# The state rows of a dense layer: from four narrow products to one wide product and a split one

### What does this kernel compute?

```python
x = attention(x, state)                 # 4 batches x (512 tokens + 32 states) x 512
h = x @ w_in                            # 512 -> 2048
x = (h - np.tanh(h)) @ w_out            # 2048 -> 512
# then eight experts, 512 -> 1024 -> 512, each weighted by a normalised gate
```

### What was edited?

The state rows leave the chain of chunks; `DC`, the chunks per quarter, falls from five to four, and a quarter begins with a batch of tokens. The state rows' `up` product now holds the rows stationary and moves all 512 hidden columns of the quarter, in step 1; the result is turned in step 3, split into high and low, and multiplied with the split second weights into one bank in step 4. The sum over the quarters is kept with the rows on the partitions (`sacc`) and turned once, in the last quarter. The pieces of m for batches 2 and 3 stand in steps 5 and 6 (before: steps 8 and 10 of 20, the first and third of the chunk `j == 2`), those for the next quarter in steps 12 and 14 of 16 (before: 16 and 18 of 20). The loads of the first weights are queued behind other inputs, and some copies of the attention stage change places.

```diff
-DC = 1 + B
+DC = B
+LATER_AT, NEXT_AT = (5, 6), (12, 14)
@@ sync: loads
-            load_x(1)
+            for b in range(2):
+                load_xT(b)
+                load_xn(b)
+            load_xT(2)
             for s in range(HF):
                 load_w1(0, s)
+            load_xn(2)
+            load_xT(3)
+            load_xn(3)
             for s in range(HF):
                 load_w2(0, s)
-            for b in range(2, B):
-                load_x(b)
@@ scalar: attention stage
-                if i - 1 in PIECES_AT:
-                    m_hi(0, *PIECES_AT[i - 1])
                 sread_copy(i)
                 if i + 1 < G:
                     probs2_T(i + 1)
+                if i - 1 in PIECES_AT:
+                    m_hi(0, *PIECES_AT[i - 1])
...
-                if i == HF:
-                    w2_hi(0, 0)
             state_tokens(G - 1)
+            w2_hi(0, 0)
@@ scalar: dense
+            def state_tanh(hb):
+                act.wait_ge(s_stu, hb + 1)
+                nc.scalar.activation(th[:], su_ps[:], ACT.Tanh).then_inc(s_sth, 1)
+            def state_hi(hb):
+                act.wait_ge(s_stT, hb + 1)
+                nc.scalar.copy(hst[:, 0], st_ps[:].rearrange("p (f n) -> p f n", f=HF)).then_inc(s_sthi, 1)
@@ vector: attention stage
                 if i - 1 in PIECES_AT:
+                    if i + 2 < G:
+                        reciprocal2(i + 2)
+                        shift1(i + 2)
                     m_lo(0, *PIECES_AT[i - 1])
@@ vector: dense
             def dense(hb, first=False, last=False):
                 for i in range(DS):
                     j, s = i // HF, i % HF
+                    if i == 5:
+                        state_sum(hb, first)
+                    hidden_dense(hb, i)
+                    if j >= 1 and s == 1:
                         dense_sum(hb, j - 1)
+                    if i == 0:
+                        w2_half_lo(hb, 1)
+                        w2_half_lo(hb, 2)
+                    if i == 1:
+                        w2_half_lo(hb, 3)
+                        state_less_tanh(hb)
+                    if i == 3:
+                        state_lo(hb)
-                    if j == 2 and s % 2 == 0 and not first:
-                        m_lo(hb, 1, s // 2)
-                    if j == 4 and s % 2 == 0 and not last:
-                        m_lo(hb + 1, 0, s // 2)
+                    if i in LATER_AT and not first:
+                        m_lo(hb, 1, LATER_AT.index(i))
+                    if i in NEXT_AT and not last:
+                        m_lo(hb + 1, 0, NEXT_AT.index(i))
@@ tensor
-                for k in range(KT):
-                    last = mm(hpsum[i % 2][:, 0:SB], st1[:, i, k, :], x_st[:, k, :], ...)
+            def state_up_dense(hb, first):
...
+                for k in range(KT):
+                    last = mm(su_ps[:], x_st[:, k, :], st1[:, 0:HF, k, :], start=(k == 0), stop=(k == KT - 1))
+            def state_turn_dense(hb):
+                pe.wait_ge(s_sg, hb + 1)
+                for s in range(HF):
+                    at = slice(s * P, (s + 1) * P)
+                    last = nc.tensor.transpose(st_ps[:, at], hs_s[:, at], ident[:])
+            def state_down_dense(hb):
+                pe.wait_ge(s_w2, hb * HF + HF)
+                pe.wait_ge(s_stlo, hb + 1)
+                for s in range(HF):
+                    mm(sd_ps[:], hst[:, 0, s, :], w2h[:, s, :], start=(s == 0), stop=False)
+                    mm(sd_ps[:], hst[:, 0, s, :], w2l[:, s, :], start=False, stop=False)
+                    last = mm(sd_ps[:], hst[:, 1, s, :], w2h[:, s, :], start=False, stop=(s == HF - 1))
+            def state_final_turn():
+                pe.wait_ge(s_sacc, DH)
+                for k in range(KT):
+                    at = slice(k * P, (k + 1) * P)
+                    last = nc.tensor.transpose(su_ps[:, at], sacc[:, at], ident[:])
@@ tensor: dense, one step
                     if i >= 2:
                         pe.wait_ge(s_hs, hb * DS + i - 1)
+                    up_batch(hb, i)
+                    if i == 1:
+                        state_up_dense(hb, first)
+                    if i == 3:
+                        state_turn_dense(hb)
+                    if (i == LATER_AT[0] and not first) or i == NEXT_AT[0]:
+                        pe.wait_ge(s_sacc, hb + 1)
+                    if i in LATER_AT and not first:
+                        m_ready(hb, 1, LATER_AT.index(i))
+                    if i in NEXT_AT and not last:
+                        m_ready(hb + 1, 0, NEXT_AT.index(i))
+                    if i == 2 * HF and last:
+                        state_final_turn()
                     if i >= 2:
                         down_dense(hb, i - 2)
+                    if i == 4:
+                        state_down_dense(hb)
+                    if i in LATER_AT and not first:
+                        m_piece(hb, 1, LATER_AT.index(i))
+                    if i in NEXT_AT and not last:
+                        m_piece(hb + 1, 0, NEXT_AT.index(i))
```

More of the change, by code:

```diff
@@ L17 @@
 DH = 2 * DENSE
-DC = 1 + B
+DC = B
 DS = DC * HF
-BS = DS - HF
 SB = B * NS
@@ L115, in build @@
         x_st = sb("state_tokens", [P, KT, SB])
-        h_st = sb("state_tokens_hidden", [P, NH, SB])
+        hst = sb("state_rows_hidden_T", [P, 2, HF, SB], f32r)
         share(end_e2, end)
@@ L167, in build @@
         reads = sb("state_reads", [P, G, D])
+        sacc = sb("state_rows_sum", [P, DM])
+        hs_s = sb("state_rows_hidden", [P, HF * P])
         share(end_sums, end_sums)
@@ L202, in build @@
         up_c, up_d = bank[4], bank[5]
+        su_ps = sd_ps = mpsum[0]
+        st_ps = mpsum[1]
         lgpsum = (bank[0], bank[2])
@@ L251, in build @@
         s_hs = sem("hidden_split")
+        s_stu = sem("state_rows_up_ready")
+        s_sth = sem("state_rows_tanh_ready")
+        s_sg = sem("state_rows_minus_tanh_ready")
+        s_stT = sem("state_rows_turned")
+        s_sthi = sem("state_rows_turned_hi_ready")
+        s_stlo = sem("state_rows_turned_split")
+        s_sdn = sem("state_rows_down_ready")
+        s_sacc = sem("state_rows_added")
+        s_sft = sem("state_rows_sum_turned")
+        s_sfin = sem("state_rows_final")
         s_acc0 = sem("acc_zeroed")
@@ L375, in chunk_final @@
         def chunk_final(c, k=KT):
-            return KT * (1 + (DH - 1) * DC + c + 1) + k
+            return KT * (1 + (DH - 1) * DC + c) + k
         def ups_done(c):
-            return (DH - 1) * DS + (c + 2) * HF
+            return (DH - 1) * DS + (c + 1) * HF
         @block.sync
@@ L387, in load_xT_group, with load_xT @@
                              xT_d[b, :, 2 * g:2 * g + 2]).then_inc(s_xT[2 * (b % 2) + g], 16)
-            def load_x(b):
+            def load_xT(b):
                 for g in range(2):
@@ L393, in load_x, with load_xn @@
                     load_xT_group(b, g)
+            def load_xn(b):
                 if b >= 2:
@@ L404, in _ @@
             sp.dma_start(sT[:], sT_d).then_inc(s_sT_in, 16)
-            load_xT_group(0, 0)
-            load_xT_group(0, 1)
-            sp.dma_start(xn[:, 0], xn_d[0]).then_inc(s_xn[0], 16)
-            load_x(1)
+            for b in range(2):
+                load_xT(b)
+                load_xn(b)
+            load_xT(2)
             for s in range(HF):
                 load_w1(0, s)
+            load_xn(2)
+            load_xT(3)
+            load_xn(3)
             for s in range(HF):
                 load_w2(0, s)
-            for b in range(2, B):
-                load_x(b)
-            with sp.Fori(0, DH - 1) as hb:
+            for hb in range(DH - 1):
                 sp.wait_ge(s_m, m_count(hb, 1, 1) + 1)
+                sp.wait_ge(s_stu, hb + 1)
                 for s in range(HF):
-                    sp.wait_ge(s_up, hb * DS + s + 1)
                     load_w1(hb + 1, s)
                 for s in range(HF):
-                    sp.wait_ge(s_up, hb * DS + s + 4)
+                    sp.wait_ge(s_w2, hb * HF + s + 1)
                     load_w2(hb + 1, s)
@@ L557, in _ @@
             w1_lo_of(0, 0, 1)
-            pool.wait_ge(s_xsh, 1)
-            minus(xsl[:].rearrange("p k n -> p (k n)"), acc[:, 2 * KT * S:2 * KT * S + KT * SB],
-                  xsh[:].rearrange("p k n -> p (k n)").bitcast(f32)).then_inc(s_xsl, 1)
             w2_lo_of(0, 0)
@@ L564, in _ @@
             w1_lo_of(0, 1, 1)
+            pool.wait_ge(s_xsh, 1)
+            minus(xsl[:].rearrange("p k n -> p (k n)"), acc[:, 2 * KT * S:2 * KT * S + KT * SB],
+                  xsh[:].rearrange("p k n -> p (k n)").bitcast(f32)).then_inc(s_xsl, 1)
             x_lo(0, X11)
@@ L696, in _ @@
                     exp1(i + 2)
-                if i == HF:
-                    w2_hi(0, 0)
             state_tokens(G - 1)
[L701 to L706, removed]
+            w2_hi(0, 0)
             def hidden_dense(hb, i):
[L710 to L713, removed]
+                n = hb * DS + i
+                act.wait_ge(s_up, n + 1)
```

(113 more changed lines are left out.)

### What does the profiler show before the change?

The page is one execution under the profiler, slowest core; times in us unless marked ns, Lnnn a source line. Parts: engine busy times, 40 slices in busy tenths (PEclk is TensorE's granted clock), DMA queues, the critical chain, the costliest instruction groups (busy, mean ns, idle before and its releaser), DMA issues.

```text
span 1774.5 us, 24194 instructions
## 1 busy us (share of the span) xinstructions
PE 1756.0 (99%) x8617; PEld 1437.8 (81%) x8617; DVE 1133.1 (64%) x1595; ACT 552.5 (31%) x854; POOL 741.7 (42%) x430
## 2 busy tenths in 40 slices
PE   7999999999999999999999999999999999999999
PEld 3887878778888888888888888888888888888887
DVE  6555555557866666666656667766666666666665
ACT  6333334532222223232222224223323223223231
POOL 3100001834444444444444456545545545545541
PEclk9999999999999999999999999999999999999999
DMA  6101020011111111111111111211111111111111
GB/s 244 48 1 48 0 83 1 1 37 36 48 48 48 48 47 47 35 42 40 47 47 47 47 47 47 101 48 48 47 54 64 47 47 47 47 59 59 47 47 59
DMA packets 26688, 89.29 MB, mean 50 GB/s; under 512 B 3088, under 2 KB 3088, under 8 KB 25872
## 3 DMA queue, kind: packets, MB, share of 16 engines
q1 hardware_dynamic: 26640, 88.63, 14.2%
HBM read 84.16 MB, written 4.46 MB: 50 GB/s over the span
## 4 chain that ended last, share of the span: by engine, by line
PE 97%; DVE 1%; DMA 1%; ACT 1%; issue 0%; POOL 0%; SPq 0%; POOLq 0%
PE bank L1417 13%; PE bank L1419 13%; PE bank L1418 13%; PE bank L1401 11%; PE bank L1402 11%; PE bank L1403 11%; PE bank L1363 3%; PE bank L1365 3%; PE bank L1364 3%; PE bank L1347 2%; PE bank L1349 2%; PE bank L1348 2%; DMA xT<-xT 1%; PE bank L1436 1%; PE bank L1336 1%; PE bank L1435 1%
## 5 line engine op out<-in xcount | busy, mean ns | idle before, releaser
L1089 DVE SCALAR_TENSOR_TENSOR yacc<-bank,gate_now,yacc 128x512 f32<-128x512 f32 x500 | 375.0, 750 | 248.6 <-PE bank L1419 247.7
L508 POOL TENSOR_TENSOR experts_w_even<-experts_w_even_whole,experts_w_even 128x1024 fp32r<-128x1024 f32 x96 | 231.2, 2409 | 251.3 <-ACT experts_w_even L779 212.6
L508 POOL TENSOR_TENSOR experts_w_odd<-experts_w_odd_whole,experts_w_odd 128x1024 fp32r<-128x1024 f32 x96 | 231.9, 2416 | 218.3 <-ACT experts_w_odd L779 168.4
L793 ACT ACTIVATE experts_hidden<-experts_hidden_whole 128x512 fp32r<-128x512 f32 x192 | 121.4, 632 | 540.6 <-DVE experts_hidden_whole L1149 287.4
L508 POOL TENSOR_TENSOR experts_w_even_whole<-experts_w_even_whole 128x256 f32<-128x256 f32 (+1 forms) x96 | 102.5, 1068 | 340.7 <-DMA experts_w_even_whole<-e 328.2
L1115 DVE SCALAR_TENSOR_TENSOR experts_hidden<-experts_hidden_whole,experts_hidden 128x512 fp32r<-128x512 f32 x192 | 235.2, 1225 | 0.7 <-ACT experts_hidden L793 0.7
L1417 PE MATMUL bank<-experts_w_odd,experts_hidden 128*128 128x512 f32 x512 | 199.5, 390 | 0.1
L1417 PE MATMUL bank<-experts_w_even,experts_hidden 128*128 128x512 f32 x512 | 199.4, 390 | 0.0
L1419 PE MATMUL bank<-experts_w_odd,experts_hidden 128*128 128x512 f32 x512 | 199.2, 389 | 0.0
L1419 PE MATMUL bank<-experts_w_even,experts_hidden 128*128 128x512 f32 x512 | 199.2, 389 | 0.0
L1418 PE MATMUL bank<-experts_w_even,experts_hidden 128*128 128x512 f32 x512 | 199.2, 389 | 0.0
(11 more groups left out here) (166 smaller groups left out, 3025.1 us busy)
## 6 DMA issues: line engine op xcount, KB each, us to landing
experts_w_even_whole<-e SPq DMA_DIRECT2D x64, 512.0 KB, 3.2
experts_w_odd_whole<-e SPq DMA_DIRECT2D x64, 512.0 KB, 3.2
st<-w SPq DMA_DIRECT2D x32, 256.0 KB, 4.6
xT<-xT SPq DMA_DIRECT2D x8, 512.0 KB, 9.2
xn<-xn SPq DMA_DIRECT2D x4, 1024.0 KB, 8.0
out<-yacc SPq DMA_DIRECT2D x9, 256.0 KB, 2.0
out<-yacc SPq DMA_DIRECT2D x2, 1024.0 KB, 4.7
sT<-sT SPq DMA_DIRECT2D x1, 256.0 KB, 2.6
```

Source lines behind the costliest of these rows:

```text
L508: return nc.gpsimd.tensor_tensor(out, a, b, ALU.subtract)
L793: nc.scalar.activation(hidden(g, i, j, 0), src, ACT.Relu).then_inc(s_hi, 1)
L1089: last = v.scalar_tensor_tensor(yacc[:, t], src[:], gcur[:, i:i + 1], yacc[:, t], ALU.mult, ALU.add)
```

### What were the times without the change?

| quantity | value |
|---|---|
| time, median of 3 runs | 1776.3 us (1775.93 to 1776.62) |
| profiled execution, its own time | 1776.34 us |
| its span in the profile | 1774.5 us |
| TensorE (PE) busy | 1756.0 us, 99% |
| VectorE (DVE) busy | 1133.1 us, 64% |
| ScalarE (ACT) busy | 552.5 us, 31% |
| GpSimd (POOL) busy | 741.7 us, 42% |
| PE share of the chain that ended last | 97% |

### What did the forecast say?

TensorE was taken to bound the dense part, so only its work and waits counted: -1.6 + 0.5 - 2.0 - 1.0 + 4.3 = +0.2 us, giving 1776.0 us, range 1771.5 to 1780.5.

### What happened to the run time?

The edit hardly moved the run time (+0.43%).

The changed kernel takes 1783.86 us (median); the ratio to the kernel before is 1.0043, with a 95% interval of 1.0032 to 1.0055. It is slower, by about 7.6 us. One of its six executions had a mean granted clock of 0.70 and took 2374.46 us; the ratio leaves it out. The profiled execution took 1782.63 us with a span of 1780.8 us, 6.3 us more than the span before; it lies 1.2 us under the median.

A forecast was written before the change was run, and what follows sets the result against it.

The forecast's parts named there:

- one new wait: Steps 5 and 6: TensorE stands still about 1.45 us for the second piece of m in three quarters, +4.3 us.
- rival on the slow side: First steps of each quarter: VectorE and ScalarE work holds TensorE 1 to 1.5 us, 1781 us; chance of slower 0.19.
- The pieces of m in neighbouring steps: Steps 5 and 6: the second piece needs the first's split, behind batch 0's four sums on VectorE; +4.3 us.
- The state rows' work: State products in each quarter: about 6.9 us instead of 7.26 us, 0.4 us less per quarter, -1.6 us in all.
- The wide product: State rows' new up product, eight records of 512 columns: about 3.5 us by columns.
- the turn: Turning the state rows' up result in each quarter: 0.50 us, as four transposes took.
- the split product: State rows' down product in each quarter: twelve split matmuls, 2.7 us.
- two changes of type: In each quarter's state work, added to the products and the turn to make about 6.9 us.
- The final turn: Turning the state rows' sum over the quarters: 0.5 us, once.
- The loads and the attention stage: Third batch's xT loaded ahead of dense weights, -2.0 us; reordered attention copies and an earlier first quarter, about -1 us.
- a wait of 2.06 us for the third batch's inputs: TensorE's wait for xT, queued behind all dense weights; loading it ahead of them would give -2.0 us.
- the reordered copies: Attention stage: with a first quarter not waiting for the last state tokens, about another -1 us.

### Why was the prediction wrong?

The forecast was no change, 1776.0 us, as the sum of a gain of about 4.1 us and a stall of 4.3 us; measured were 1783.86 us against 1776.3 us.

The step that failed: the forecast counted TensorE's own work and one new wait, and put at nothing what the change does to the order of work on GpSimd. That order is the main cause of the loss. In the last quarter GpSimd prepares the experts' inputs. Before, the low part of the state rows stood early in its queue and had its input at once. The change moves ScalarE's copy, which gives that input, to step 10 of the quarter, and puts the low part behind the first expert's weights but still ahead of all work on tokens. GpSimd stood 4.79 us for it while the inputs of its next operation, on a block of tokens, were there. All its sums came some 5 us later, ScalarE waited for one of them ahead of a tanh, and TensorE stood 4.8 us and then ran eight matmuls at 0.43 instead of 0.23 us. With that one operation put behind GpSimd's token sums the changed kernel took 1778.56 us, 5.3 us less. The kernel before, with only this operation and its copy made late, took 1783.52 us instead of 1776.16 us. That this equals the change's whole loss is chance: in the changed kernel this order, the stall told below (3.4 to 3.6 us) and the gains add up to it.

The forecast followed TensorE, ScalarE and VectorE through the start of a quarter, and did not follow the fourth engine through its end. Its rival on the slow side, 1781 us by a stall of 1 to 1.5 us at the start of each quarter, came nearer in time but not in cause: no wait stands there.

GpSimd took its work in order here: the split of a token block, whose copy by ScalarE ended at 326.5 us, began only at 332.51 us, behind the state rows' split. The Trainium skill's page "TensorE: Matmul & The Clock Gate" (section "Architectural detail: the array is 16× 32×32, not 1× 128×128") calls ScalarE and VectorE strict FIFO, and GpSimd strict FIFO for each of its cores. This trace agrees for GpSimd.

The slow matmuls behind the wait are the granted clock: it was 1.00 before TensorE stood for 4.8 us, and starts 0.43 us apart are its lower level, 1.2 GHz, against 0.227 us at 2.4 GHz. The Trainium skill's page "TensorE: Matmul & The Clock Gate" (section "Wait — 56ns, not 53.3ns?") gives 426.7 and 215.7 ns for 512 columns at the two levels. The trace agrees at the lower level and is a little longer at the upper one. Where the wait was 1.06 us, in the changed kernel with only GpSimd's order mended, the clock stayed at 1.00.

The pieces of m in neighbouring steps: foreseen as a stall of 1.45 us in three quarters, since VectorE splits the first piece behind the four sums of batch 0. TensorE stood 1.3 us in step 6 of each. With its wait placed one output block before the end of the down product, behind three blocks (2.04 us together), each of quarters 2 and 3 got 1.47 us shorter and the kernel 3.4 to 3.6 us. The size of this term was right, and its cause in part: ScalarE's copies of the piece ended only 0.2 us before the sums, so that the sums alone make some 0.6 us of the stall, by an estimate from the rows.

The state rows' work: foreseen as 0.4 us less per quarter. It was 0.64 us in the first quarter, which has neither loss, and 0.62 and 0.52 us in the next two with both losses taken away. The wide product was counted at 3.5 us and took 3.43 us, the turn 0.44 us for 0.50 us, the split product 2.72 us for 2.7 us. Most of the rest is the 0.2 us that the forecast added for two changes of type, which these figures already contain. The final turn took 0.44 us, counted as 0.5 us. In f32 the wide product saved little by its width: before, sixteen matmuls of 128 columns, two records each, at 0.114 us a record took 3.65 us for the same 2,048 columns, and it took 3.43 us. The forecast's 3.5 us is a little under what its own row gives. The larger gain came from the down product, where twelve split matmuls (2.72 us) replace the other half of the 7.26 us, 3.6 us. An f32 matmul of 512 columns took 3.43 / 4 = 0.86 us, 3.8 times the fp32r one of 0.227 us. The Trainium skill's page "FP8 and Floating Point Precision" (section "TensorE Precision Notes") gives four passes through the array for true FP32. The 3.8 measured here are near that.

The loads and the attention stage: foreseen as -3.0 us, of which -2.0 us were a wait of 2.06 us for the third batch's inputs. That wait was read from one execution. It is absent with the new order of loads, in four traces, but also in the trace of the kernel before with GpSimd's operation and its copy late, which has the old order. So it is no steady cost of the old order. With the new order the dense layer began at 48.21, 48.86, 49.37 and 49.57 us in the four traces, with the old one at 49.84 and 48.56 us: no gain is shown, and the -1.63 us of this stage in the table is not the change's for certain. The other -1.0 us, from the reordered copies, did not come: from the first piece to the first dense product the stage took 17.19 us before and 17.50 us after. There TensorE now waits for VectorE's split ahead of three pieces, 0.55, 1.54 and 1.53 us, where before waits of about the same sum (3.5 us) lay on other products.

In the profiled execution the terms add up: about -2.1 us for the state work with its final turn, -1.6 us in the attention stage, +4.4 us for three stalls of 1.47 us, +6.4 us behind GpSimd's order, and -0.8 us for two waits of the kernel before that are gone make the 6.3 us of the span. With both orders mended the kernel took 1774.56 us, 0.9991 of before (0.9981 to 1.0000): what is left of the change is at most a small gain.

### What carries over to other kernels?

When work is moved to a later time, look at every queue in which its consumer stands ahead of something else: an operation of 1.3 us whose input came late held back GpSimd, then ScalarE, VectorE and TensorE, and cost 5.3 us in the changed kernel and 7.4 us in the kernel before, though GpSimd had been idle 58% of the span. Place a wait as late as the product allows: one moved by three matmul blocks gave back 1.5 us a quarter. A wait seen in one execution is not yet a cost of the program, unless something in the order of the work makes it come again.

### What did the runs show of the hardware?

A stand of TensorE cost more than its length: 4.8 us of waiting brought 1.6 us of matmuls at the lower clock behind it, 3.4 us long. In the trace of the changed kernel with only TensorE's wait placed later, the granted clock also fell in the attention stage, to a mean of 0.61 from 45 to 49 us, behind a wait of 1.54 us for a split: a piece of m took 1.96 us instead of 1.09 us, and the dense layer began at 49.57 us. The three other traces of that stage with the same waits show no such fall, and starts from 48.21 to 49.37 us. Why it fell in this one stays open.
